# Spectral mixing and two MLPs: inverse rows spread over every fourth partition, two more filler products, an earlier token load

**Profiler page.** One profiled execution on the slowest core, in us unless ns is written; L12 is line 12 of the kernel. 1 busy time (PEld: TensorE's weight loads), 2 busy tenths in 40 slices (PEclk: granted clock), 3 DMA queues, 4 the chain that ended last, 5 costly groups with the idle time before them and its releaser, 6 DMA issues.

```text
span 1164.3 us, 15259 instructions
## 1 busy us (share of the span) xinstructions
PE 1140.4 (98%) x5026; PEld 925.5 (79%) x5026; DVE 753.2 (65%) x1198; ACT 678.7 (58%) x1202; POOL 73.5 (6%) x110
## 2 busy tenths in 40 slices
PE   7988999999999999999999999999999999999998
PEld 2356888788887888888888888888888888888887
DVE  0636677778778777667565567565657665677665
ACT  3635556666766666556555556555556555556654
POOL 0432410001210000000000000000000000000000
PEclk9779999999999999999999999999999999999999
DMA  8995966664565666444545354545354544443430
GB/s 270 365 317 180 303 238 222 233 212 148 185 222 198 229 230 208 162 137 149 187 154 180 128 170 149 185 153 177 128 170 139 179 166 167 156 132 137 184 118 35
DMA packets 67063, 215.42 MB, mean 185 GB/s; under 512 B 6024, under 2 KB 30376, under 8 KB 66504
## 3 DMA queue, kind: packets, MB, share of 16 engines
q1 hardware_dynamic: 63732, 204.36, 51.5%
q0 software_dynamic: 1824, 8.32, 2.0%
q10 hardware_dynamic: 1428, 1.76, 0.5%
HBM read 169.98 MB, written 44.43 MB: 184 GB/s over the span
## 4 chain that ended last, share of the span: by engine, by line
PE 94%; DMA 2%; DVE 2%; ACT 1%; issue 1%; SPq 0%; DVEq 0%; ACTq 0%
PE pre L1525 16%; PE pre L1526 16%; PE pre L1527 16%; PE acc L1525 13%; PE acc L1527 13%; PE acc L1526 13%; PE pre L1490 2%; PE pre L1450 1%; PE acc L1490 1%; DMA x_fg<-x_dram 1%; DMA d_in<-c_early 1%; PE acc L1458 1%; DMA c_early<-b_tail 0%; PE acc L1497 0%; PE pre L1475 0%
## 5 line engine op out<-in xcount | busy, mean ns | idle before, releaser
L1525 PE MATMUL pre<-area,ups 128*128 128x512 f32 (+1 forms) x840 | 328.1, 391 | 4.6 <-DVE prod_bg L1187 1.5
L1526 PE MATMUL pre<-area,ups 128*128 128x512 f32 (+1 forms) x840 | 325.3, 387 | 0.0
L1527 PE MATMUL pre<-area,ups 128*128 128x512 f32 (+1 forms) x840 | 325.2, 387 | 0.0
L1098 ACT CAST ring<-sig 128x512 fp32r<-128x512 f32 (+1 forms) x336 | 205.0, 612 | 192.1 <-DVE sig L1335 192.1
L1525 PE MATMUL acc<-ring,downs 128*128 128x512 f32 (+1 forms) x672 | 260.3, 387 | 2.6 <-DVE ring L1341 2.2
L1527 PE MATMUL acc<-ring,downs 128*128 128x512 f32 (+1 forms) x672 | 259.5, 386 | 0.0
L1526 PE MATMUL acc<-ring,downs 128*128 128x512 f32 (+1 forms) x672 | 259.3, 386 | 0.0
L1341 DVE TENSOR_TENSOR ring<-sig,ring 128x512 fp32r<-128x512 f32 (+1 forms) x336 | 226.1, 680 | 7.4 <-ACT ring L1098 0.2
L1311 DVE TENSOR_TENSOR pre<-pre,p_sb 128x512 f32<-128x512 f32 (+1 forms) x120 | 82.6, 688 | 218.7 <-PE pre L1527 214.2
L1335 DVE TENSOR_TENSOR sig<-sig,pre 128x512 f32<-128x512 f32 (+1 forms) x252 | 167.8, 672 | 37.5 <-ACT sig L1090 33.1
L1525 PEld LDWEIGHTS pre<-area,ups 128*128 128x128 f32 x840 | 158.3, 188 | 40.0 <-DVE pre L1311 3.3
(11 more groups left out here) (102 smaller groups left out, 660.5 us busy)
## 6 DMA issues: line engine op xcount, KB each, us to landing
ups<-up_scratch SPq DMA_DIRECT2D x100, 896.0 KB, 4.6
downs<-down_scratch SPq DMA_DIRECT2D x70, 512.0 KB, 5.1
up_scratch<-ups SPq DMA_DIRECT2D x20, 896.0 KB, 5.2
down_scratch<-downs SPq DMA_DIRECT2D x14, 512.0 KB, 3.7
filt_bg<-filt_dram SPq DMA_DIRECT2D x12, 512.0 KB, 6.5
x_fg<-x_dram SPq DMA_DIRECT2D x15, 384.0 KB, 8.3
raws<-w_dram SPq DMA_DIRECT2D x16, 256.0 KB, 6.9
out_dram<-o_sb POOLq DMA_DIRECT2D x8, 512.0 KB, 4.6
```

What stands on the lines that cost most here:

```text
L1098: nc.scalar.copy(ring(q, pos)[0][:, 0:w], sig[:, pos, 0:w]).then_inc(gh_ready, 1)
L1525: nc.tensor.matmul(dst, wh, h, start=start, stop=False, skip_group_check=onto)
L1526: nc.tensor.matmul(dst, wh, l, start=False, stop=False, skip_group_check=onto)
L1527: return nc.tensor.matmul(dst, wl, h, start=False, stop=stop, skip_group_check=onto)
```

**Old kernel.**

| what | value |
|---|---|
| median of 3 runs | 1164.24 us |
| profiled execution, its own time | 1166.08 us |
| its span in the trace | 1164.3 us |
| TensorE busy | 1140.4 us (98%) |
| VectorE / ScalarE / GpSimd busy | 753.2 / 678.7 / 73.5 us |
| mean granted TensorE clock | 0.987 |
| TensorE busy in 0 to 86 us | 72.23 us |
| TensorE busy in 125 to 1164 us | 1034.17 of 1039 us |
| DMA share in 0 to 86 us | 0.99 |

**Task.**

```python
x: (2, 3008, 256)
X = np.fft.rfft(x, axis=1)                   # 1505 frequencies
Y = X * (filt_r + 1j * filt_i)[None, :, :]
y = np.fft.irfft(Y, n=3008, axis=1).reshape(6016, 256)
z = (sigmoid(y @ w_gate) * (y @ w_val)) @ w_out      # w_gate, w_val (256, 1536), w_out (1536, 256)
h = z @ w_in                                         # (256, 2048)
out = (h * sigmoid(1.702 * h)) @ w_out2              # (2048, 256), fp32
```

**Change tried.** The 96 inverse rows lay on partitions 0 to 95. Now frequency k, row r lies on partition 4 * (4 * (k % 8) + r) + k // 8: three sets of 32 rows, each on every fourth partition; the partitions between stay zero, set once by GpSimd, and stage D contracts over all 128. Each fetch of inverse rows becomes three. The first tokens' rows are fetched in four pieces, each behind the stores that it needs, instead of two. Two further fillers stand ahead of stage D, and the second token piece of batch 1 is asked for ahead of the wait for stage A's stores.

```diff
-C_PIECES = [(0, 6), (6, 10), (10, 14), (14, 18), (18, 24)]
+C_PIECES = [(0, 4), (4, 8), (8, 12), (12, 16), (16, 18), (18, 24)]
+D_SETS = 3
+D_PER_SET = K2 // D_SETS
+D_FIRST = [(0, 8), (8, 16), (16, 18), (18, 24)]
+FILLERS = 4
...
+def d_partition(k, row):
+
+    return 4 * (4 * (k % D_PER_SET) + row) + k // D_PER_SET
...
-        mat_d = mats[0:2 * SLOTS, 3, :]
+        mat_d = mats[:, 3, :]
...
+        def d_place_of(k0, k1):
+
+            p0 = d_partition(k0, 0)
+            return slice(p0, p0 + 16 * (k1 - k0 - 1) + 13, 4)
+
+        def first_d(piece):
+
+            k0, k1 = D_FIRST[piece]
             n = d_rows(0)[1]
-            return d_in[4 * k0:4 * k1, 0:n, :], c_early[0, k0:k1, :, 0:n, :].rearrange("k q i c -> (k q) i c")
+            return (d_in[d_place_of(k0, k1), 0:n, :],
+                    c_early[0, k0:k1, :, 0:n, :].rearrange("k q i c -> (k q) i c"))
...
-                sp.dma_start(early_rows(0, k0, k1), spectrum(k0, k1)[0:4 * EARLY, :, :]).then_inc(c0_stored, 16)
+                sp.dma_start(early_rows(0, k0, k1), spectrum(k0, k1)[0:4 * EARLY, :, :]).then_inc(c0_stored[p // 2], 16)
+
+            def load_first_d(piece, stores):
+                sp.wait_ge(c0_stored[piece], 16 * stores)
+                dst, src = first_d(piece)
+                sp.dma_start(dst, src).then_inc(d_loaded, 16)
...
-                    sp.dma_start(d_in[0:2 * SLOTS, at:at + b - a, :],
-                                 rows[t // TILES_B, :, :, a - a0:b - a0, :].rearrange("k q i c -> (k q) i c")
-                                 ).then_inc(d_loaded, 16)
+                    for k0 in range(0, K2, D_PER_SET):
+                        k1 = k0 + D_PER_SET
+                        sp.dma_start(d_in[d_place_of(k0, k1), at:at + b - a, :],
+                                     rows[t // TILES_B, k0:k1, :, a - a0:b - a0, :].rearrange("k q i c -> (k q) i c")
+                                     ).then_inc(d_loaded, 16)
...
             load_filt(0)
+            load_x(1, 1)
             sp.wait_ge(a_stored, 16 * (A_CHUNKS // 2))
             load_filt(1)
             for p in range(2, len(BC_PIECES)):
                 load_b(p)
                 load_filt(p)
-                if p == 2:
-                    load_x(1, 1)
             load_x(1, 2)
             for n in range(2):
                 load_up(n)
-            for p in range(4):
+            for p in range(5):
                 store_c_early(p)
                 load_x(1, p + 3)
-            load_x(1, 7)
-            sp.wait_ge(c0_stored, 64)
-            dst, src = first_d(0, MAIN)
-            sp.dma_start(dst, src).then_inc(d_loaded, 16)
+                if p == 3:
+                    sp.wait_ge(d_zeroed, 1)
+                    load_first_d(0, 2)
+            load_first_d(1, 2)
+            load_first_d(2, 1)
             for n in range(2, UP_RING):
                 load_up(n)
             load_down(0)
...
         def _(pool):
+            nc.gpsimd.memset(d_in[:, :, :], 0.0).then_inc(d_zeroed, 1)
...
-                                          d_in[0:2 * SLOTS, i - i0, k * P:(k + 1) * P],
+                                          d_in[:, i - i0, k * P:(k + 1) * P],
...
-            for bank in (1, 2):
+            for n in range(FILLERS):
+                bank = 1 + n % 2
                 nc.tensor.matmul(pre[:, bank, :], mat_b, flat(mats[:, 0:4, :]), start=True, stop=True)
```

More of the change, by code:

```diff
@@ L311, in d_loads @@
 def d_loads(t):
-    return 2 + sum(len(d_segments(u)) for u in range(2, t + 1))
+    return len(D_FIRST) + D_SETS * sum(len(d_segments(u)) for u in range(2, t + 1))
+def d_partition(k, row):
+    return 4 * (4 * (k % D_PER_SET) + row) + k // D_PER_SET
 def piece_of(j):
@@ L344, in fourier_constants @@
         for q in range(2):
-            mat_d[2 * h + q:2 * SLOTS:4, h * M2:(h + 1) * M2] = back[q]
+            for k in range(K2):
+                mat_d[d_partition(k, 2 * h + q), h * M2:(h + 1) * M2] = back[q, k]
     return np.concatenate([mat_a, mat_b, mat_c, mat_d], axis=1).astype(np.float32)
@@ L564, in spectral_mlp @@
         mats_loaded, sign_loaded = sem("mats_loaded"), sem("sign_loaded")
-        zeroed = sem("zeroed")
+        zeroed, d_zeroed = sem("zeroed"), sem("d_zeroed")
         x_loaded = [[sem(f"x_loaded{b}_{p}") for p in range(n)] for b, n in enumerate((len(X_FIRST), X_PIECES))]
@@ L581, in spectral_mlp @@
         c_done, c_evac = sem("c_done"), sem("c_evac")
-        c0_stored, c_stored, cb_stored = sem("c0_stored"), sem("c_stored"), sem("cb_stored")
+        c0_stored, c_stored, cb_stored = [sem(f"c0_stored{p}") for p in range(3)], sem("c_stored"), sem("cb_stored")
         c0_last_stored = sem("c0_last_stored")
@@ L619, in late_rows @@
             return c_late[b, k0:k1, :, :, :].rearrange("k q i c -> (q i) k c")
-        def first_d(k0, k1):
+        def d_place_of(k0, k1):
[3 more added lines that the diff above has]
+            k0, k1 = D_FIRST[piece]
             n = d_rows(0)[1]
-            return d_in[4 * k0:4 * k1, 0:n, :], c_early[0, k0:k1, :, 0:n, :].rearrange("k q i c -> (k q) i c")
+            return (d_in[d_place_of(k0, k1), 0:n, :],
+                    c_early[0, k0:k1, :, 0:n, :].rearrange("k q i c -> (k q) i c"))
         def raw_of(n):
@@ L781, in _ @@
                 load_down(q)
-            sp.wait_ge(d_loaded, 32)
+            sp.wait_ge(d_loaded, 16 * len(D_FIRST))
             for n in range(2):
@@ L1053, in _ @@
             act.wait_ge(c0_last_stored, 16)
-            dst, src = first_d(k0, k1)
+            dst, src = first_d(len(D_FIRST) - 1)
             act.dma_start(dst, src).then_inc(d_loaded, 16)
```

**After the run.** New time over old: 0.9961, so close to no change.

The changed kernel took 1159.94 us (median of six runs, 1158.56 to 1162.89), the kernel before 1164.13 us, measured beside it (1161.82 to 1165.81). The ratio is 0.9961, 95% interval [0.9946, 0.9975]. The profiled execution of after is the slowest of its six: 1162.89 us, span 1161.0 us, 3.3 us under the span of before.

What follows compares the result with a forecast made beforehand. TensorE never rests from about 125 us, so only the 86 us start-up, ended by the last spectrum rows, could gain. If the clock holds, 4.5 + 1 + 1 + 1 = 7.5 us, otherwise 2; expected 1157.5 us, range 1152 to 1163.

Steps and rivals of the forecast that it cites:

- The inverse at full clock: Start-up, 48 inverse matmul records: 5.1 us if the clock holds, 5.4 less, 4.5 counted; holding given six in ten.
- The sign that it leaned on: TensorE before kept clock 1.00 while only 10.07 of 15 us busy, taken as speaking for the clock holding.
- What keeps the clock: Ahead of the inverse: two more fillers, 1.96 us at full clock, leave about 1.1 us of idle time.
- a hole of 3.1 us: TensorE's idle time before the change, from the fillers' end at 72.49 us to the inverse's start at 75.57.
- What the fetches gain: Start-up, last fetch of inverse rows: earlier and smaller fetches save 1 us of its 8.26.
- less company: Earlier, smaller fetches leave less traffic beside the last fetch of inverse rows, worth 1 us.
- The token piece: Start-up: the earlier token piece removes TensorE's 1.01 us wait and lets the clock rise sooner, 1 us by estimate.
- The first products: The products after the inverse, slow too before the change, give 1 us more at most.
- the threefold fetches: Feared slowdown: separate issues crowd full DMA queues, last fetch 4 us longer, kernel near 1168 us; slower given 0.05.
- the 7.5 of the sum: Total start-up gain forecast if the clock holds: 4.5 + 1 + 1 + 1 us.
- its better case: The clock holds through the inverse: 7.5 us gained, six in ten; otherwise 2 us.

**Why the prediction was right in the time and wrong in part of the way.**

The forecast was 1157.5 us (1152 to 1163); the kernel took 1159.94 us. The gain was 4.2 us (ratio 0.9961, interval [0.9946, 0.9975]) where 6.7 were forecast.

The main cause of the measured gain: with the inverse rows on every fourth partition, the transfers that bring them back are faster, the rows are there when TensorE wants them, and the inverse runs at 2.4 GHz in 5.45 us in place of 1.2 GHz and 10.47 us. With only the spread added to the kernel before (the new partitions, the fetches in three sets and a contraction over 128 rows) the kernel took 1160.60 us (0.9951 of before [0.9933, 0.9968]), and the last packet of inverse rows ended at 71.49 us in place of 74.30. With the whole change, but its rows side by side on partitions 0 to 95, it took 1165.53 us (1.0010 [0.9990, 1.0029]); with the contraction back to 96 rows as well, 1167.14 us (1.0019 [1.0002, 1.0035]). In the stretch from 65 to 70 us the DMA engines were full both before and with the spread alone, and moved 259 GB/s before and 367 GB/s with the spread.

Step by step:

- **The inverse at full clock: right.** The forecast gave the inverse 5.1 us if the clock held, at six chances in ten, and counted 4.5 us of gain. It took 5.45 us, 5.0 us less than before. The sign that it leaned on, that TensorE had kept its clock in 90 to 105 us of the kernel before while 10.07 of 15 us busy, does not carry: in the same stretch of the changed kernel it was busy for 12.66 us and the clock was 0.89.
- **What keeps the clock: wrong.** The forecast put it down to two more fillers that narrow a hole of 3.1 us to 1.1 us. There was no hole left to narrow: with two fillers in the changed kernel the inverse began at 72.72 us without waiting and the kernel took 1158.34 us. The two extra fillers cost 1.7 us in the profiled executions. Added alone to the kernel before, they left a hole of 1.43 us, the clock fell during the inverse (8.71 us), and the kernel took 1162.05 us (0.9975 [0.9959, 0.9991]).
- **What the fetches gain: mis-sized.** The forecast took 1 us, "less company", and no more since the DMA share was 1.02. In the changed kernel the last packet of the rows ended at 70.68 us in place of 74.30, and with two fillers TensorE used them at 72.72 us in place of 75.57. A share of 1 says that the engines are occupied, not that they move all they can: the 72 packets of the first rows took 719 ns each on average in the kernel before, and 452 ns with the spread alone, in the same order of the queue; in the changed kernel 642 ns, and 721 ns with its rows side by side. The kernel before itself moved 382 GB/s at a share of 1.02 in 80 to 86 us, against 259 GB/s in 65 to 70 us.
- **The token piece: wrong as far as seen.** The forecast gave it 1 us. TensorE's wait for it (1.01 us) went, and the product of stage B behind it began at 38.83 us in place of 40.31. But stage A's last store took 6.79 us in place of 5.21, beside the early piece, and the last token piece was asked for at 61.05 us, behind the first fetch of rows. TensorE then waited 1.28 us for it, and the fillers began at 70.93 us in place of 70.53: nothing was won by then. No run varied this piece alone, so what it adds or costs by itself stays open.
- **The first products: right.** The forecast gave them 1 us at most. From the end of the inverse to the first down product the kernel before took 19.0 us and the changed kernel 18.0.
- **What comes later: left out.** The forecast saw "the threefold fetches" as a danger for the first tokens alone. The start-up did gain 7.17 us by the first down product: 5.0 in the inverse, 1.1 by its earlier start and 1.0 behind it. That this is so close to the 7.5 of the sum is in part luck, as the inverse gave more than it was counted for and the token piece nothing. But the rows of the third token tile are fetched by six transfers in place of two, whose issue took 9.3 us of the queue in place of 4.8, and at 118 us TensorE waited 2.29 us for them and then ran at a clock of 0.69 for 4 us. That gave back 3.9 us of the profiled execution. With these six asked for one step earlier the wait was gone and the profiled span was 1156.4 us in place of 1161.0; the median moved by only 0.7 us (1159.25 us), so how much an average run loses there stays open. That this wait comes only because the MLP starts earlier does not suffice: with the rows side by side, 96 contracted and the fetches still in three, the first down product stood at 104.02 us, about as late as before (105.08), and the wait was 2.36 us. With the two old fetches and four fillers it was 0.68 us with that product at 102.64 us, so the earlier start has a part in it.

The time lies in a range of 11 us, and on the way there the two misses partly cancelled: the fetches gained more than they were given, and a later fetch gave part of it back. The forecast is also nearer to its better case than its own chances make it: 7.5 us at six in ten and 2 us at four in ten average to 5.3 us, or 1158.9 us.

That the rows' place works on the transfers and not on TensorE is shown twice: the inverse took 5.45 us over 96 rows side by side and over 128, and with 128 contracted but the rows side by side the kernel still took 1165.53 us. Why those two kernels are no faster than the one before is argued from their timelines: they keep the change's order of the queue, the last token piece behind a wait for stores and a fetch of rows. With 96 contracted it landed at 71.25 us (68.05 in the changed kernel), and the clock fell ahead of the fillers, which took 5.80 us. With 128 contracted the store of the last spectrum rows took 8.95 us (6.2 in the changed kernel) and held up the same point. Whether the new order gains anything by itself where the fetches are fast is not settled: with two fillers the changed kernel took 1158.34 us (1156.89 to 1162.18) and the spread alone 1160.60 us (1158.29 to 1162.34), and the ranges overlap.

The Trainium skill, SBUF — State Buffer, section "Door 1: The DMA port swizzle", gives a reason: the rate of a transfer depends on how many of the memory's 16 ports its partitions reach, and partitions 0 to 63 reach only the 8 even ones. By its formula each set of 32 rows on every fourth partition reaches all 16. The measured direction agrees: 259 GB/s side by side, 367 GB/s spread. No run here shows the ports themselves.

**What to carry to other kernels.**

Where the DMA share is 1, look at the GB/s beside it: if other stretches of the same kernel move more, ask on which partitions the data lands before you reorder or split transfers. Filler products cost their full time as soon as the data is there, so when a change makes data come earlier, take the fillers down again. And follow a layout to its last user: a split that pays in the start-up stood in a later fetch's way.

**What the runs showed of the hardware.**

- The same 72 packets of 11,264 bytes took 452 ns each with their rows on every fourth partition and 719 ns on partitions 0 to 71, with the DMA share at 1.02 and 1.00 in 65 to 70 us. In the changed kernel, with other traffic beside them, it was 642 against 721 ns.
- How long a hole costs the clock was not the same each time. In the changed kernel idle times of 1.28 and 0.87 us, 2 us apart, left the granted clock at 1.00. With the spread alone, 0.96 and 0.87 us were followed by 0.66 on average over 70 to 75 us. With four fillers added to the kernel before, a hole of 1.43 us was followed by 2 us at 1.00, and then the clock fell to 0.50 in the midst of the inverse.
- The clock rose again during the fillers: where it had dropped ahead of them, four took 5.80 us (3.67 at full clock) and two took 3.57 us (1.96), and the inverse behind ran at 1.00. The Trainium skill, TensorE: Matmul & The Clock Gate, section "What's actually happening", says that "the default state is throttled, and activity releases the throttle"; these rows agree.
